# Attention and two MLPs on one core: the 1e-9 of the softmax sums moves to ScalarE, the bias tables are made by three engines

**Profiler page.** How to read it: one execution, slowest core, us unless ns; L and a number is a source line. 1 busy time by engine, 2 the same in 40 slices (tenths; PEclk the granted TensorE clock), 3 DMA queues, 4 the chain that set the end, 5 groups by cost and what they waited for, 6 DMA issues and landing times.

```text
span 488.8 us, 8176 instructions
## 1 busy us (share of the span) xinstructions
PE 480.9 (98%) x3128; PEld 409.8 (84%) x3128; DVE 260.1 (53%) x690; ACT 144.0 (29%) x367; POOL 182.9 (37%) x256
## 2 busy tenths in 40 slices
PE   8999999999999999999999999999999999999997
PEld 7778787888998988989888888888888888888885
DVE  7989985687756767653344334333433343334330
ACT  4878773343233242431111111121111112111111
POOL 4689996999930041030999960000000000000000
PEclk9999999999999999999999999999999999999999
DMA  7998561310000005422000000020000002000002
GB/s 190 261 229 226 157 202 49 110 64 1 1 1 0 2 0 176 168 69 104 1 0 1 1 1 0 0 87 0 1 0 1 0 1 79 9 1 1 0 1 86
DMA packets 17209, 27.89 MB, mean 57 GB/s; under 512 B 1488, under 2 KB 8208, under 8 KB 17168
## 3 DMA queue, kind: packets, MB, share of 16 engines
q1 hardware_dynamic: 16352, 26.95, 17.9%
q10 hardware_dynamic: 816, 0.39, 0.3%
HBM read 24.20 MB, written 3.15 MB: 56 GB/s over the span
## 4 chain that ended last, share of the span: by engine, by line
PE 91%; POOL 4%; DVE 2%; ACT 1%; issue 1%; DVEq 0%; POOLq 0%; ACTq 0%
PE bank L680 27%; PE bank L697 27%; PE bank L576 14%; PE bank L603 14%; PE bank L534 3%; PE bank L517 3%; PE bank L588 2%; PE bank L500 2%; POOL pr L422 2%; ACT pr L729 1%; POOL xl L383 1%; POOL wil L383 1%; DVE den L1043 0%; DVE sb L1035 0%; DVE bias L1025 0%
## 5 line engine op out<-in xcount | busy, mean ns | idle before, releaser
L1194 DVE TENSOR_SCALAR gw<-bank,acol 128x512 f32<-128x512 f32 x48 | 36.0, 750 | 143.2 <-PE bank L680 142.8
L890 ACT ACTIVATE gh<-gw 128x512 fp32r<-128x512 f32 x48 | 30.2, 632 | 209.9 <-PE bank L697 206.9
L680 PE MATMUL bank<-xh,w1h 128*128 128x512 f32 x192 | 75.0, 391 | 0.0
L680 PE MATMUL bank<-xh,w1l 128*128 128x512 f32 x192 | 74.7, 389 | 0.0
L680 PE MATMUL bank<-xl,w1h 128*128 128x512 f32 x192 | 74.7, 389 | 0.0
L697 PE MATMUL bank<-w2h,gh 128*128 128x512 f32 x192 | 74.7, 389 | 0.0
L697 PE MATMUL bank<-w2l,gh 128*128 128x512 f32 x192 | 74.7, 389 | 0.0
L697 PE MATMUL bank<-w2h,gl 128*128 128x512 f32 x192 | 74.7, 389 | 0.0
L729 ACT ACTIVATE pr<-sb,nmx 128x168 f32<-128x168 f32 x96 | 40.6, 424 | 18.4 <-DVE nmx L1035 18.4
L422 POOL TENSOR_SCALAR pr<-pr,inv 128x168 f32<-128x168 f32 x96 | 38.2, 419 | 14.2 <-DVE inv L1046 14.2
L603 PE MATMUL bank<-lnh,woh 128*128 128x384 f32 x128 | 42.9, 335 | 0.0
(11 more groups left out here) (99 smaller groups left out, 786.4 us busy)
## 6 DMA issues: line engine op xcount, KB each, us to landing
w_raw<-in_moe_w_in SPq DMA_DIRECT2D x4, 1024.0 KB, 6.1
w_raw<-in_moe_w_out SPq DMA_DIRECT2D x4, 1024.0 KB, 10.2
vw<-in_v SPq DMA_DIRECT2D x8, 384.0 KB
out<-ostg SPq DMA_DIRECT2D x12, 256.0 KB, 3.5
qT<-in_q SPq DMA_DIRECT2D x7, 384.0 KB, 4.3
kT<-in_k SPq DMA_DIRECT2D x7, 384.0 KB, 5.2
wi_raw<-in_moe_w_in SPq DMA_DIRECT2D x4, 512.0 KB, 4.9
wo_raw<-in_moe_w_out SPq DMA_DIRECT2D x4, 512.0 KB, 4.4
```

Of the source, the lines that this page charges most:

```text
L680: last = nc.tensor.matmul(gps[n % 4], w[:, q, kk, P * c:P * (c + 1)], x, start=(kk == 0 and w is w1h and x is hi), stop=(kk == KD - 1 and ...
L890: nc.scalar.activation(gh[n % GRING][:, :], gw[:, n % 2, :], ACT.Copy).then_inc(gh_ready, 1)
L1194: nc.vector.tensor_scalar(dst, src, 0.0, acol[:, f:f + 1], ALU.min, ALU.mult).then_inc(gneg_done, 1)
```

**Timings so far.**

| | before |
|---|---|
| median of 3 runs | 490.61 us |
| profiled execution, its own time | 490.64 us |
| span of that execution | 488.8 us |
| PE busy | 480.9 us (98%) |
| DVE busy | 260.1 us (53%) |
| ACT busy | 144.0 us (29%) |
| POOL busy | 182.9 us (37%) |
| PE share of the chain that ended last | 91% |

**Computes.**

```python
# attention: B=2, H=8, S=768, D=64, n_global=8, n_local=96
scores = scale * q @ k.T
is_global = pos[None, :] < n_global
is_local = (rel >= 0) & (rel < n_local)          # rel = query - key
keep = is_global | is_local
dist = where(is_global & ~is_local, n_local, abs(rel))
scores = where(keep, scores - slopes[h] * dist, -1e9)
a = exp(scores - max(scores))
a = a / (sum(a) + 1e-9)
x = a @ v                                        # then [B*S, H*D] = [1536, 512]
# first MLP, 512 -> 1024 -> 512
h = x @ w_in
solu = h * exp(h - max(h)) / (sum(exp(h - max(h))) + 1e-9)
x = (layernorm(solu) * g_ln) @ w_out
# second MLP, 512 -> 2048 -> 512
h = x @ w1
out = (maximum(h, 0) + alpha * minimum(h, 0)) @ w2
```

**Change tried.** Three things change. (1) The small addition `den = rsum + 1e-9` is made by ScalarE, behind its four exponentials of a step and ahead of its eviction of transposed probabilities; VectorE only makes the reciprocal. `rsum`, `den` and `inv` become 4 wide instead of 5. (2) One table `dist` holds distance and mask together (the mask as +1e30), and the bias of a head is `-slope * dist`, one operand instead of two. (3) Heads 0 to 3 are made by ScalarE, ahead of its first exponentials; heads 4 and 5 by GpSimd; heads 6 and 7 by VectorE in step 1. Before, VectorE made all eight, two before the first step and two in each of steps 0, 1 and 2. The output products are unchanged, 384 wide.

```diff
-    SUMS = 5
+    SUMS = 4
@@ constants of the attention
+        def slope(h):
+            return 2.0 ** (-8.0 * (h + 1) / H) / SCALE
+        dist = tab[:, 2, :]
@@ gpsimd
-            pool.wait_ge(bias_made, 1)
+            pool.wait_ge(tab_ready, 1)
+            for h in (4, 5):
+                last = nc.gpsimd.tensor_scalar(bias[:, h, :], dist, -slope(h), 1.0, ALU.mult, ALU.mult)
+            last.then_inc(bias_pool, 1)
@@ scalar
+            def sums(m):
+                act.wait_ge(exp_done, 2 * m + 2)
+                wait(act, inv_ready, m)
+                nc.scalar.activation(den[:, :], rsum[:, m % 2, :], ACT.Copy, bias=1e-9).then_inc(den_ready, 1)
...
+            act.wait_ge(tab_ready, 1)
+            for h in range(4):
+                last = nc.scalar.activation(bias[:, h, :], dist, ACT.Copy, scale=-slope(h))
+                if h % 2:
+                    last.then_inc(bias_act, 1)
...
                 exps(2 * m)
                 exps(2 * m + 1)
+                sums(m)
                 if m >= LAG_T:
                     evac_p0(m - LAG_T)
@@ vector, tables()
-                step(nc.vector.tensor_scalar(far[:, :], gpos, ng, -MASKED, ALU.is_ge, ALU.mult))
-                nc.vector.tensor_scalar(dist, near, nl, None, ALU.min)
-                step(nc.vector.scalar_tensor_tensor(mask, near, nl, far[:, :], ALU.is_ge, ALU.mult))
-            def bias_of(hp):
-                dist, mask = tab[:, 1, :], tab[:, 2, :]
-                for h in (2 * hp, 2 * hp + 1):
-                    slope = 2.0 ** (-8.0 * (h + 1) / H) / SCALE
-                    last = nc.vector.scalar_tensor_tensor(bias[:, h, :], dist, -slope, mask, ALU.mult, ALU.add)
-                last.then_inc(bias_made, 1)
+                step(nc.vector.tensor_scalar(far[:, :], gpos, ng, MASKED, ALU.is_ge, ALU.mult))
+                step(nc.vector.scalar_tensor_tensor(far_off, near, nl, far[:, :], ALU.is_ge, ALU.mult))
+                nc.vector.scalar_tensor_tensor(dist, near, nl, far_off, ALU.min, ALU.add).then_inc(tab_ready, 1)
+            def last_bias():
+                for h in (H - 2, H - 1):
+                    last = nc.vector.tensor_scalar(bias[:, h, :], dist, -slope(h), None, ALU.mult)
+                last.then_inc(bias_dve, 1)
@@ vector, inverses(m)
-                dve.wait_ge(exp_done, 2 * m + 2)
-                wait(dve, inv_ready, m)
-                nc.vector.tensor_scalar(den[:, :], rsum[:, m % 2, :], 1e-9, None, ALU.add).then_inc(den_ready, 1)
                 dve.wait_ge(den_ready, m + 1)
                 wait(dve, pn_ready, m - 1)
                 nc.vector.reciprocal(inv[:, m % 2, :], den[:, :]).then_inc(inv_ready, 1)
@@ vector, the start and the loop of steps
-            bias_of(0)
-            dve.wait_ge(sums_set, 1)
...
-                if m + 1 < H // 2:
-                    bias_of(m + 1)
+                if m == 1:
+                    last_bias()
```

More of the change, by code:

```diff
@@ L230, in attention_then_two_mlps @@
         zeros_ready, pt_zeros_ready = sem("zeros_ready"), sem("pt_zeros_ready")
-        tab_step, bias_made, sums_set = sem("tab_step"), sem("bias_made"), sem("sums_set")
+        tab_step = sem("tab_step")
+        tab_ready, bias_act, bias_pool, bias_dve = sem("tab_ready"), sem("bias_act"), sem("bias_pool"), sem("bias_dve")
         glob_ready = sem("glob_ready")
@@ L1007, in tables @@
             def tables():
-                near, dist, mask = (tab[:, n, :] for n in range(3))
-                r, gpos, nl, ng = rel_i[:, 0, :], rel_i[:, 1, :], lim[:, 0:1], lim[:, 1:2]
+                near, far_off, r, gpos = tab[:, 0, :], tab[:, 1, :], rel_i[:, 0, :], rel_i[:, 1, :]
+                nl, ng = lim[:, 0:1], lim[:, 1:2]
                 dve.wait_ge(iota_done, 4)
@@ L1030, in maxes @@
                 dve.wait_ge(s_done, n // 2 + 1)
-                dve.wait_ge(bias_made, min(u, H // 2 - 1) + 1)
+                if n % TILES == 0 and u < H // 2:
+                    if u < 2:
+                        dve.wait_ge(bias_act, u + 1)
+                    elif u == 2:
+                        dve.wait_ge(bias_pool, 1)
+                    else:
+                        dve.wait_ge(bias_dve, 1)
                 wait(dve, exp_done, n - RING + 1)
@@ L1063, in evac_x @@
                     .then_inc(x_ready, 1)
-            nc.vector.memset(rsum[:, :, SUMS - 1:SUMS], 1.0).then_inc(sums_set, 1)
             nc.vector.memset(kT[:, :, 0:REG], 0.0)
```

**Predicted.** The prediction took TensorE as the limit in the attention, so only its waits could shrink. It summed 490.6 - 0.6 (waits) + 0.1 (start) = 490.1 us, with a range of 489.2 to 491.3 us.

**After the run.** The edit hardly moved the run time (-0.32%).

| | before | after |
|---|---|---|
| median of 7 runs | 490.61 us (490.23 to 490.63) | 489.04 us (489.00 to 489.08) |
| profiled execution, its own time | 490.64 us | 489.08 us |
| span | 488.8 us | 487.3 us |
| DVE busy | 260.1 us | 250.1 us |
| ACT busy | 144.0 us | 150.5 us |

The ratio of after to before is 0.9968, 95% interval 0.9958 to 0.9978: faster by 1.57 us, 0.3%.

The account below looks back on a forecast made before the run.

Parts of the forecast that it names:

- The direction: Whole kernel: 490.1 us against 490.6; faster by over 0.2% had chance 0.29, within 0.2% 0.56, slower 0.15.
- the mechanism for one wait: Attention: VectorE's addition took 1.27 us during GpSimd's subtraction, delaying inverses and GpSimd by 1.1 us; ScalarE should avoid this.
- the sum of TensorE's waits: Attention: waits of 0.44 us from 50 us and 0.35 us from 65 us cap the gain at 0.8; 0.6 counted.
- The wait for x's split: Before the first MLP: the addition's 1.1 us delays GpSimd, whose chain ends in the wait for x.
- The start: Start of attention: ScalarE's eviction, behind the addition, releases the second transposes last; 0.1 us lost.
- the lighter bias work: Start: ScalarE makes four biases, about 0.45 us each, before its first exponential; VectorE loses bias work in steps 0 and 2.
- The step: Attention: TensorE's own work fills each step of 2.77 us, and TensorE should stay the limit.
- ScalarE's part of a step: Attention steps: ScalarE gets about 0.27 us more, from 2.26 to 2.53 us of 2.77.
- the way to a slower kernel: Attention: addition costs ScalarE 0.45 us or more, about 2.85 us a step, 1.6 us over 20 steps, 492.0; slower: 0.15.
- A step that also copies global keys: Each third attention step: ScalarE's part, with the addition and this copying, at about 2.8 us.

**Why the prediction was wrong.**

**The main cause.** The kernel became 1.57 us faster for the greater part because VectorE no longer has an addition that GpSimd's subtractions hold up. In the kernel before, two of the 24 additions met a subtraction of 1.27 or 1.28 us and took 1.19 and 1.27 us instead of 0.17, and each cost TensorE a wait of about 0.4 us. With a reciprocal in the addition's place (the 1e-9 left out), VectorE as loaded as before, the kernel took 489.61 us against 490.18 us of the kernel before on the same chip, ratio 0.9988 (0.9979 to 0.9997), and TensorE was busy for all of the 50 us from 20 to 70 us, where it had been busy for 49.19. From trace to trace that is 1.04 us, 490.64 to 489.60. With the addition alone moved to ScalarE the kernel took 489.39 us, 0.9984 (0.9975 to 0.9993). With the addition put back on VectorE and only the biases changed it took 490.33 us, 1.0003 (0.9994 to 1.0012).

**The direction was right, and the mechanism for one wait.** The prediction saw the long addition at 49.16 us and said that on ScalarE it would not be held: there all 24 took 205 to 207 ns. In the Trainium skill, "SBUF — State Buffer", section "Who interferes with whom", VectorE's second pair of ports is also GpSimd's, and is locked for a whole instruction by the one that comes first. The traces agree on VectorE's side: an addition that started at 32.11 us, 0.11 us behind the subtraction, ended with it, and one that started at 38.34 us, 0.07 us ahead of the next subtraction, took 0.17 us. That subtraction does not show that it was held in turn: it took 1.28 us, as others did.

**The step that failed: the sum of TensorE's waits.** The prediction capped the gain at 0.8 us from two waits, 0.44 us between 50 and 65 us, which is the one behind the addition at 49.16 us, and 0.35 us between 65 and 80 us, which is the one for x's split (GpSimd's splitting of x into a high and a low part, which the first MLP needs). It counted 0.6 of them. It left out the stretch from 35 to 50 us, where TensorE was busy for 14.63 of 15.00 us. That idle time is one wait of 0.37 us at 36.28 us, behind a second long addition of 1.19 us at 32.11 us, four links earlier: inverse, maxima, exponentials, ScalarE's eviction. The trace filed it as "issue". All three waits are gone in the kernel after. Measured between landmarks on TensorE, the steps from the third transposes to the last ahead of the first MLP became 0.97 us shorter and the wait for the split 0.37 us, 1.34 us together, against the 0.6 that was counted.

**The wait for x's split had another cause than was said.** The prediction put it down to the 1.1 us that the addition at 49.16 us lost. With only the biases changed the last long addition stood at 42.98 us, and the wait was 0.35 us all the same. With reciprocals in the additions' place nothing was held up, and 0.24 us of the wait stayed; it went when ScalarE made the addition. VectorE makes its small operations of a step behind its copy of transposed probabilities, and two of them put the inverses, and with them GpSimd, 0.24 us later than one. The other tenth of a microsecond fits the short hold-ups: seven more of the 24 additions in the kernel before took 0.24 to 0.38 us and ended with a multiplication or a cast of GpSimd, among them the last three ahead of the split. No run separates these from the long ones.

```profile
67.91 1.55 POOL L422 TENSOR_SCALAR pr<-pr,inv 128x168 f32<-128x168 f32 x4
...
69.12 0.38 DVE L1043 TENSOR_SCALAR den<-rsum 128x5 f32<-128x5 f32 x1
...
71.52 0.70 PE L576 MATMUL bank<-wih,xh 128*128 128x512 f32 x2 [0.35 <-POOL xl L383]
```

These lines are the kernel before's: four multiplications that end at 69.46 us, an addition that ends at 69.50 us, and TensorE's wait for the split.

**The start had the wrong sign.** The prediction took the start as 0.1 us lost. One half of that was right: with the addition alone moved ScalarE's eviction, now behind the addition, became the last to release the second transposes, and they came 0.26 us later, at 16.58 instead of 16.32 us. The other half, what the lighter bias work gives, was too small. The four biases on ScalarE took 1.60 us, not 1.8, and its first exponential came at 8.55 instead of 8.81 us; GpSimd's first four multiplications took 1.78 instead of 2.13 us, beside 0.71 instead of 1.09 us of VectorE's bias work. With the biases alone changed the third transposes came 0.60 us earlier, with both changes 0.29 us earlier.

```profile
7.04 1.60 ACT L823 ACTIVATE bias<-tab 128x336 f32<-128x336 f32 x4 [2.33 <-DVE tab L1039]
...
8.55 0.42 ACT L738 ACTIVATE pr<-sb,nmx 128x168 f32<-128x168 f32 x1
...
10.88 1.78 POOL L431 TENSOR_SCALAR pr<-pr,inv 128x168 f32<-128x168 f32 x4 [2.04 <-DVE inv L1068]
```

These lines are the kernel after's timeline at the start: the four biases, the first exponential, and GpSimd's first multiplications.

**What held.** The step stayed at 2.77 us, set by TensorE's own work. ScalarE's part of a step was forecast at 2.53 us and measured 2.51 (from 21.43 to 23.94 us), up from 2.26, so the way to a slower kernel, ScalarE as the limit, did not come. The addition takes 0.21 us there. A step that also copies global keys was put at about 2.8 us and took 2.64 (from 51.75 to 54.39 us). The price of that slower way did not add up as written: an addition of 0.45 us gives 2.26 + 0.45 = 2.71 us, still less than the 2.77 of a step, and 1.6 us on top of 490.6 are 492.2 us, not 492.0.

**The load of VectorE is a small part.** Two reciprocals, the second waiting for the first, in place of the addition and the reciprocal kept the load and lost the waits in the steps. The kernel with the addition on ScalarE alone took 489.39 us and the one with two reciprocals 489.61 on the same chip, so taking the operation off VectorE brings about 0.2 us beside the main cause. One more reciprocal in each step of the kernel after gave 489.23 against 489.04 us, about 0.2 us again, but the two were measured on different chips.

**What stays open.** The kernel before had a median of 490.61 us beside the kernel after, 490.63 in a later set and 490.18 on another chip, levels 0.4 us apart, which is the size of one of TensorE's waits. The level is not the chip's alone: in each of the three sets one execution stood at the other (490.23, 490.24 and 490.74 us). Two traces, both near 490.6 us, show the same two long additions; none near 490.2 us was got. So the size of the main cause hangs on the level: keeping VectorE's load and taking away only the hold-ups gave 0.57 us against the median of 490.18 us, and 1.04 us from trace to trace (490.64 to 489.60 us). The share of the biases is open too. Alone they show 0.6 us at the start in their trace and nothing in the medians (490.33 against 490.18 us). On top of the moved addition they brought the third transposes from 19.35 to 18.95 us and the time from 489.39 to 489.04 us, which suggests about 0.35 us, but from two chips.

**What to carry to other kernels.**

When an engine shares a port with another, look at the longest case of each small operation beside its median, for all cases of the line and not for the worst alone: 1268 ns against 172 ns is a collision, and each one may have a wait of its own some links later. Add up the idle time of the limiting engine over every stretch, and trace the waits named "issue" back by hand: the one at 36.28 us was ScalarE's eviction, held back by an addition that had begun 4.2 us earlier. Moving a small operation off the shared port is worth it even to an engine where it takes longer (0.21 instead of 0.17 us), as long as that engine keeps room in the step. It brings a second, smaller gain where the old engine made the operation behind other work: here the inverses came 0.24 us earlier in each step.

**What the runs showed of the hardware.**

- A held-up operation of VectorE shows in the trace as a long one, not as idle time: additions over 4 columns took 1.18 us and over 5 columns 1.19 and 1.27 us, and ended with GpSimd's subtraction of 1.27 or 1.28 us.
- GpSimd's shorter operations hold up too: seven of the 24 additions of the kernel before took 0.24 to 0.38 us instead of 0.15 to 0.17 and ended with a multiplication or a cast of GpSimd, as the one of 0.38 us at 69.12 us.
- Reciprocals over 4 or 5 columns were never held up: 188 to 192 ns in 24 cases of the kernel before, 166 to 180 ns in 24 of the kernel after, some of them inside a subtraction.
- An addition in the form with two inputs (SCALAR_TENSOR_TENSOR) was held up as the one with one input: 1.19 and 1.23 us. The same section of the Trainium skill, "SBUF — State Buffer", "Who interferes with whom", has it that two inputs in SBUF contend with a GpSimd instruction that reads SBUF; these two cases agree.
- The profile of the kernel before and its second trace, of other executions, have the long additions at 32.11 and 32.10 us and at 49.16 and 49.15 us: at this level of the time the collisions repeat from one execution to the other.
